# Feature folds and class folds moved between engines in a fused attention, channel-mix and Fourier kernel

## The edit

In the mix stage GpSimd now also does the second fold over features (even and odd, near minus far and near plus far), so that `x2f` reaches DRAM with both folds done: ten operations for a half instead of four, and four stores of single chunks instead of two of pairs. The order of GpSimd's work in a half changes a little. In the Fourier stage the mirror folds and the clearing of edges are gone, and a class fold touches three or two of the four chunks instead of all; all four class folds are on GpSimd. VectorE's token fold stands behind tile 4 instead of tile 1. The two buffers for `x2T` are swapped, and the load of the second batch's `x2T` is issued after the first store of `u`, instead of ahead of the stage. The product's operands are renumbered; the number of matmuls and their shapes stay.

```diff
 def fold_class(e, b, c):
...
-        far = x[:, :, HALF - first:HALF - first - count:-1]
-        e.tensor_tensor(fold[:, :, class_at[c]:class_at[c + 1]], x[:, :, first:first + count], far,
-                        ALU.subtract if c in (1, 2) else ALU.add).then_inc(odd_folded if c else even_folded, 1)
+        e.tensor_tensor(g_parts(fold, c), g_parts(x, c, slice(first, first + count)),
+                        g_parts(x, c, slice(HALF - first, HALF - first - count, -1)),
+                        ALU.subtract if c in (1, 2) else ALU.add).then_inc(class_done, 1)
-    def fold_edge(e, b, c):
...
-    def fold_mirror(e, b, c):
...
+        return x[:, 2:4, of] if c % 2 else x[:, 0:3, of]      # g_parts
 store_x2
-                sp.dma_start(x2f_dram[b, :, p::2, at], x2f[:, p]).then_inc(x2f_stored[p], DMA)
+                for s, k in (((1, 0), (0, 2)), ((2, 1), (3, 3)))[p]:
+                    sp.dma_start(x2f_dram[b, :, k, at], x2f[:, s]).then_inc(x2f_stored[p], DMA)
 sync engine, between the stages and in fourier
-        load_x2T(1)
-                if q == 0 and 1 <= b < B - 1:
+                if q == 0 and b < B - 1:
                     load_x2T(b + 1)
 vector engine, fourier
-                    if i == 1:
+                    if i == 4:
                         fold_tokens(dve, b + 1, 0)
-                    if i == 3:
-                        fold_class(dve, b + 1, 0)
-                    if i == 4:
-                        fold_edge(dve, b + 1, 0)
-                    if i == 5:
-                        fold_mirror(dve, b + 1, 0)
...
-                if not last and q == 0:
-                    fold_edge(dve, b + 1, 1)
-                    fold_mirror(dve, b + 1, 1)
 gpsimd
         def fold_features(m):
+            less, even, odd, far_even, far_odd = (x2f[:, s] for s in range(5))
+            pool.wait_ge(x2_made, 4 * m + 2)
             for p in range(2):
-                pool.wait_ge(x2_made, 4 * m + (2 * p + 2))
-                after(pool, x2f_stored[p], DMA * m)
-                pool.tensor_tensor(x2f[:, p, 0], x2o[:, 2 * p], x2o[:, 2 * p + 1], ALU.add)
-                pool.tensor_tensor(x2f[:, p, 1], x2o[:, 2 * p + p], x2o[:, 2 * p + 1 - p], ALU.subtract).then_inc(x2f_made, 1)
+                after(pool, x2f_stored[p], 2 * DMA * m)
+            pool.tensor_tensor(even, x2o[:, 0], x2o[:, 1], ALU.add)
+            pool.tensor_tensor(odd, x2o[:, 0], x2o[:, 1], ALU.subtract)
+            pool.wait_ge(x2_made, 4 * m + 4)
+            pool.tensor_tensor(far_even, x2o[:, 2], x2o[:, 3], ALU.add)
+            pool.tensor_tensor(far_odd, x2o[:, 3], x2o[:, 2], ALU.subtract).then_inc(x2f_step, 1)
+            pool.wait_ge(x2f_step, 2 * m + 1)
+            pool.tensor_tensor(less, even, far_even, ALU.subtract)
+            pool.tensor_tensor(even, even, far_even, ALU.add).then_inc(x2f_made, 1)
+            pool.wait_ge(x2f_made, 2 * m + 1)
+            pool.tensor_tensor(far_even, odd, far_odd, ALU.subtract)
+            pool.tensor_tensor(odd, odd, far_odd, ALU.add).then_inc(x2f_step, 1)
+            pool.wait_ge(x2f_step, 2 * m + 2)
+            pool.tensor_tensor(odd[0:1], x2o[0:1, 0], x2o[0:1, 1], ALU.subtract)
+            pool.tensor_tensor(far_even[0:1], x2o[0:1, 2], x2o[0:1, 3], ALU.subtract).then_inc(x2f_made, 1)
 fourier
                 fold_tokens(pool, b + 1, 1)
-                for c in range(1, CLS):
+                for c in range(CLS):
                     fold_class(pool, b + 1, c)
-                for c in range(2, CLS):
-                    fold_edge(pool, b + 1, c)
-                for c in range(2, CLS):
-                    fold_mirror(pool, b + 1, c)
```

More of the change, by code:

```diff
@@ L106, in build @@
     start.close()
-    stage_gap = sb(one, "stage_gap", [P, 512])
+    stage_gap = sb(one, "stage_gap", [P, 512 - HALF])
     x2o = sb(one, "x2o", [P, NC, HALF])
-    x2f = sb(one, "x2f", [P, 2, 2, HALF])
+    x2f = sb(one, "x2f", [P, 5, HALF])
     omu = sb(one, "omu", [P, 2, NC])
@@ L237, in build @@
     sum_done, diff_done2 = sem("sum_done"), sem("diff_done2")
-    even_folded, odd_folded = sem("even_folded"), sem("odd_folded")
-    even_ready, odd_ready = sem("even_ready"), sem("odd_ready")
+    x2f_step = sem("x2f_step")
+    class_done = sem("class_done")
     g_hi_done, g_lo_done = sem("g_hi_done"), sem("g_lo_done")
@@ L554, in fold_tokens, with g_parts @@
         near, far = x2fT[:, :, 0:HALF], x2fT[:, :, HALF:S]
[L555 to L558, removed]
+        after(e, class_done, CLS * b - (0 if g else 2))
         e.tensor_tensor(ed[:, g, :, 0:HALF], near, far, ALU.subtract if g else ALU.add).then_inc(diff_done2 if g else sum_done, 1)
-    def class_ready(e, b, c):
-        e.wait_ge(odd_ready if c > 1 else even_ready, 2 * b + c % 2 + 1)
+    def g_parts(x, c, of=None):
+        of = of or slice(class_at[c], class_at[c + 1])
+        return x[:, 2:4, of] if c % 2 else x[:, 0:3, of]
     def fold_class(e, b, c):
@@ L570, in fold_class @@
         count = class_at[c + 1] - class_at[c]
-        far = x[:, :, HALF - first:HALF - first - count:-1]
-        e.tensor_tensor(fold[:, :, class_at[c]:class_at[c + 1]], x[:, :, first:first + count], far,
-                        ALU.subtract if c in (1, 2) else ALU.add).then_inc(odd_folded if c else even_folded, 1)
-    def fold_edge(e, b, c):
-        e.wait_ge(*((odd_folded, 5 * b + c) if c else (even_folded, 3 * b + 1)))
-        e.memset(fold[0:1, 2 if c % 2 else 3, class_at[c]:class_at[c + 1]], 0.0).then_inc(odd_folded if c > 1 else even_folded, 1)
-    def fold_mirror(e, b, c):
[L580 to L587, removed]
+        e.tensor_tensor(g_parts(fold, c), g_parts(x, c, slice(first, first + count)),
+                        g_parts(x, c, slice(HALF - first, HALF - first - count, -1)),
+                        ALU.subtract if c in (1, 2) else ALU.add).then_inc(class_done, 1)
     def x_bank(q):
@@ L699, in load_x2T @@
             for c in range(NC):
-                sp.wait_ge(x2_stored[c], DMA * 2 * (b + 1))
+                sp.wait_ge(x2_stored[c], DMA * 2 * (B if b == 1 else b + 1))
             if b > 1:
                 sp.wait_ge(x_full, NT * (b - 1))
-            sp.dma_start((x2T_odd if b % 2 else x2T)[:], x2_dram[b]).then_inc(x2T_in[b % 2], DMA)
+            sp.dma_start((x2T if b % 2 else x2T_odd)[:], x2_dram[b]).then_inc(x2T_in[b % 2], DMA)
         def load_x2fT(b):
             for p in range(2):
-                sp.wait_ge(x2f_stored[p], DMA * 2 * (b + 1))
+                sp.wait_ge(x2f_stored[p], 2 * DMA * 2 * (b + 1))
             sp.dma_start(x2fT[:], x2f_dram[b]).then_inc(x2fT_in, DMA)
@@ L1093, in turn_x2 @@
                     mm = pe.transpose(x_bank(q)[0:TOK, c * P:(c + 1) * P],
-                                      (x2T_odd if b % 2 else x2T)[:, c, 2 * TOK * j + g:2 * TOK * (j + 1):2],
+                                      (x2T if b % 2 else x2T_odd)[:, c, 2 * TOK * j + g:2 * TOK * (j + 1):2],
                                       (flip if c % 2 else ident)[:])
@@ L1114, in features @@
                     middle = a == 0 and odd == 0
-                    mm = split3(y_bank(i)[0:rows, of], g_hi[:, 2 * odd, tok], g_lo[:, 2 * odd, tok],
+                    mm = split3(y_bank(i)[0:rows, of], g_hi[:, 2 * a + odd, tok], g_lo[:, 2 * a + odd, tok],
                                 feat_hi[:, a, 0, of], feat_lo[:, a, 0, of], True, not middle)
                     if middle:
-                        pe.matmul(y_bank(i)[0:rows, of], g_hi[:, 1, tok], feat_hi[:, 0, 1, of], start=False, stop=False)
-                        mm = pe.matmul(y_bank(i)[0:rows, of], g_lo[:, 1, tok], feat_hi[:, 0, 1, of], start=False, stop=True)
+                        pe.matmul(y_bank(i)[0:rows, of], g_hi[:, 2, tok], feat_hi[:, 0, 1, of], start=False, stop=False)
+                        mm = pe.matmul(y_bank(i)[0:rows, of], g_lo[:, 2, tok], feat_hi[:, 0, 1, of], start=False, stop=True)
                 mm.then_inc(y_full, 1)
@@ L1378, in split_fold @@
             after(act, y_full, TILES * b)
-            class_ready(act, b, c)
+            act.wait_ge(class_done, CLS * b + c + 1)
             act.copy(g_parts(g_hi, c), g_parts(fold, c)).then_inc(g_hi_done, 1)
@@ L1721, in gated @@
                 after(dve, x2_stored[c], DMA * m)
-                after(dve, x2f_made, 2 * m - (1 - c // 2))
+                after(dve, x2f_made, 2 * m)
                 dve.tensor_tensor(x2o[:, c], bank[c][:, 0:HALF], gate[:, c], ALU.mult).then_inc(x2_made, 1)
@@ L1852, in add_u @@
                 for p in range(2):
-                    dve.wait_ge(x2f_stored[p], DMA * 2 * B)
+                    dve.wait_ge(x2f_stored[p], 2 * DMA * 2 * B)
             x = x_bank(q)
@@ L2065, in fold_features @@
         def fold_features(m):
+            less, even, odd, far_even, far_odd = (x2f[:, s] for s in range(5))
+            pool.wait_ge(x2_made, 4 * m + 2)
             for p in range(2):
-                pool.wait_ge(x2_made, 4 * m + (2 * p + 2))
-                after(pool, x2f_stored[p], DMA * m)
```

(12 more changed lines are left out.)

## The computation

```python
def _moe2_ref(x, w_ch1, w_ch2):
    X = np.fft.fft(x, axis=1)          # over 576 tokens
    X = np.fft.fft(X, axis=2)          # over 512 features
    u = x + np.real(X)
    mu = np.mean(u, axis=-1, keepdims=True)
    var = np.mean((u - mu) ** 2, axis=-1, keepdims=True)
    un = (u - mu) / np.sqrt(var + 1e-06)
    return u + np.maximum(un @ w_ch1, 0.0) @ w_ch2

def reference(**inputs):
    # attention: exp(q - max) over features, exp(k - max) over tokens, q (k^T v)
    # channel mix: xk, xr = mixes of x with the token before it;
    #   sigmoid(xr @ w_r) * (max(xk @ w_k, 0) ** 2 @ w_v)
    x = _moe_ref(_attn_ref(q, k, v).transpose(0, 2, 1, 3).reshape(8, 576, 512), ...)
    return _moe2_ref(x, ...)
```

## Where the time went without the edit

| what | value |
|---|---|
| median of three runs | 1563.14 us (1562.39 to 1563.76) |
| profiled execution: time, span | 1557.48 us, 1555.7 us |
| granted TensorE clock, mean over the span | 0.998 of full speed |
| TensorE busy | 1507.4 us (97%) |
| VectorE busy | 906.4 us (58%) |
| ScalarE busy | 593.1 us (38%) |
| GpSimd busy | 480.8 us (31%) |
| Fourier stage, 655 to 797 us: TensorE, VectorE, GpSimd busy | 127.99, 129.75, 103.10 us of 142 |

### One profiled run, no edit

The page is one execution under the profiler, slowest core; times in us unless marked ns, Lnnn a source line. Parts: engine busy times, 40 slices in busy tenths (PEclk is TensorE's granted clock), DMA queues, the critical chain, the costliest instruction groups (busy, mean ns, idle before and its releaser), DMA issues.

```text
span 1555.7 us, 25385 instructions
## 1 busy us (share of the span) xinstructions
PE 1507.4 (97%) x9232; PEld 1357.4 (87%) x9232; DVE 906.4 (58%) x1620; ACT 593.1 (38%) x1108; POOL 480.8 (31%) x328
## 2 busy tenths in 40 slices
PE   4799999999999999998999999999999999999999
PEld 3799999999999999988888888888888888888887
DVE  6657464647464645389968677326842496226523
ACT  4565464645454555344434422223132223222121
POOL 3534242515151516588717323001210031002100
PEclk9999999999999999999999999999999999999999
DMA  9541415150505003287669975526562555246631
GB/s 197 123 109 45 111 42 117 35 121 30 121 30 121 30 30 92 94 309 261 207 203 347 379 252 197 178 95 230 176 230 95 202 192 188 95 149 216 200 124 68
DMA packets 197592, 235.18 MB, mean 151 GB/s; under 512 B 122565, under 2 KB 144262, under 8 KB 195462
## 3 DMA queue, kind: packets, MB, share of 16 engines
q1 hardware_dynamic: 196454, 234.09, 46.7%
q10 hardware_dynamic: 1056, 0.00, 0.0%
HBM read 173.23 MB, written 60.82 MB: 150 GB/s over the span
## 4 chain that ended last, share of the span: by engine, by line
PE 87%; DVE 8%; issue 2%; ACT 1%; SPq 1%; DMA 1%; DVEq 0%; POOL 0%; ACTq 0%
PE bank L332 27%; PE bank L334 26%; PE bank L333 26%; PE bank L927 2%; PE bank L954 2%; PE bank L1081 1%; PE bank L940 1%; DVE y_lo L1834 1%; PE bank L1093 1%; DVE kmix L1564 1%; DVE qmax L1616 1%; DVE kmix L1562 1%; DVE kmix L1566 0%; DMA x_scratch<-x2o 0%; ACT prev L1296 0%
## 5 line engine op out<-in xcount | busy, mean ns | idle before, releaser
L332 PE MATMUL bank<-ring,h_split 128*128 128x512 f32 x576 | 224.6, 390 | 0.0
L334 PE MATMUL bank<-ring,h_split 128*128 128x512 f32 x576 | 224.1, 389 | 0.0
L333 PE MATMUL bank<-ring,h_split 128*128 128x512 f32 x576 | 224.1, 389 | 0.0
L332 PE MATMUL bank<-uf,ring 128*128 128x512 f32 x512 | 201.7, 394 | 1.7 <-DVE uf L1904 1.7
L334 PE MATMUL bank<-uf,ring 128*128 128x512 f32 x512 | 199.6, 390 | 0.0
L333 PE MATMUL bank<-uf,ring 128*128 128x512 f32 x512 | 199.3, 389 | 0.0
L2184 POOL TENSOR_TENSOR unT<-unT 128x1024 f32<-128x1024 f32 x16 | 39.5, 2482 | 400.0 <-DVE uf L1972 305.7
L332 PE MATMUL bank<-sq_hi,wv_hi 128*128 128x288 f32 x512 | 160.8, 314 | 0.5 <-DVE sq_lo L1742 0.3
L332 PE MATMUL bank<-xk_hi,wk_hi 128*128 128x288 f32 x512 | 154.6, 302 | 6.6 <-DVE sq_lo L1742 4.8
L1747 DVE SCALAR_TENSOR_TENSOR bank<-bank,relu 128x288 f32<-128x288 f32 x128 | 59.2, 462 | 171.9 <-ACT relu L1336 171.7
L333 PE MATMUL bank<-xk_lo,wk_hi 128*128 128x288 f32 x512 | 152.0, 297 | 0.0
(11 more groups left out here) (218 smaller groups left out, 3536.4 us busy)
## 6 DMA issues: line engine op xcount, KB each, us to landing
ring<-w_scratch SPq DMA_DIRECT2D x176, 512.0 KB, 4.2
w_scratch<-ring SPq DMA_DIRECT2D x28, 512.0 KB, 5.1
kn<-in_k SPq DMA_DIRECT2D x64, 144.0 KB, 3.2
vn<-in_v SPq DMA_DIRECT2D x64, 144.0 KB, 3.6
x_scratch<-x2o SPq DMA_DIRECT2D x64, 144.0 KB, 2.0
x2f_scratch<-x2f SPq DMA_DIRECT2D x32, 288.0 KB, 2.7
x2fT<-x2f_scratch SPq DMA_DIRECT2D x8, 1152.0 KB, 7.8
un<-u_scratch SPq DMA_DIRECT2D x9, 1024.0 KB, 7.6
```

The lines of the kernel that those rows point to most:

```text
L332: nc.tensor.matmul(out_, l_hi, r_hi, start=first, stop=False)
L333: nc.tensor.matmul(out_, l_hi, r_lo, start=False, stop=False)
L334: return nc.tensor.matmul(out_, l_lo, r_hi, start=False, stop=last)
```

## Measured

The kernel now needs 1.2% more time.

The changed kernel took 1579.97 us (median of four runs, 1577.14 to 1581.64) against 1562.77 us for the kernel before beside it (1557.19 to 1563.76): a ratio of 1.0117, 95% interval 1.0092 to 1.0143. It is slower by about 17 us. The profiled execution after took 1581.64 us with a span of 1579.8 us; the one before took 1557.48 us at a mean granted clock of 0.998. Of the fourteen executions of the kernel before that were timed beside the experiments, six took 1557.1 to 1558.6 us at a granted clock of 0.997 or 0.998, and eight took 1563.3 to 1567.8 us at 0.989 to 0.992, so the trace before shows the quicker kind. The two traces therefore differ by 24.2 us, more than the medians.

What follows compares the result with a forecast made beforehand. The prediction took TensorE, busy for 97% of the span, to bound the kernel. It summed 1563.1 - 6.5 (Fourier stage) + 3 (crossing), with nothing for the mix stage, to about 1559.6 us, range 1555.8 to 1564.0 us.

Steps and rivals of the forecast that it cites:

- GpSimd has idle time in the mix stage for six more operations: Mix stage: GpSimd's idle time was to take the six added operations of every half, counted as nothing.
- The way to a slower kernel that it named: Crossing loses 5 us, later x2T load 2 us, VectorE 0.3 us in each of sixteen halves: about 1568 us; slower 0.11.
- The saving forecast for the Fourier stage: Fourier batches two to seven: 0.9 us saved in each, plus about 1 us where VectorE also normalises or splits weights: 6.5 us.
- The loss at the crossing: Between mix and Fourier stages: six more GpSimd operations before the last x2f store, about 5 us longer, 3 us counted lost.
- The stores did land faster: At the crossing: stores land faster without the second x2T load beside them, so only 3 of 5 us count as lost.

## Afterwards

### Why the prediction was wrong

The kernel was forecast 3.5 us faster, at 1559.6 us, and became 17 us slower by the medians. The main cause is in the mix stage: the change puts GpSimd's subtraction of the maxima of `q` (one operation of 2.76 us) ahead of the feature fold, where it meets VectorE's maximum over `k`. VectorE's instruction went from 1.72 to 3.98 us on average, TensorE waited 2.6 us on average in each of six batches instead of 0.2, its clock fell after three of these waits, and the stage ended 19.1 us later. Two runs show it: moving that operation alone in the kernel before cost as much (1582.3 us, the stage ending at 676.6 us), cutting it into six pieces in the changed kernel gave it all back (1559.2 us, the stage ending at 655.4 us), and in both the length of VectorE's instruction went with it (3.98 and 1.52 us). That 1559.2 us is close to the forecast does not confirm its sum: in the profile of that kernel the Fourier stage took 146.1 us, no less than in the changed kernel.

The step that failed is the one that said that GpSimd has idle time in the mix stage for six more operations, and counted nothing there, where the stage lost 19.1 us. Idle time it had: with the subtraction in pieces ahead of the fold, the six operations cost the stage nothing. But the change also reordered GpSimd's work, and the forecast asked only whether GpSimd would be done in time, not which VectorE instruction each of its operations would stand beside. The way to a slower kernel that it named, GpSimd's work slowing VectorE by 0.3 us a half, had the right kind of cause; the size was 2.3 us in one VectorE instruction a batch, because VectorE waited for what was left of GpSimd's long operation and for the short one behind it, and VectorE there stands right ahead of TensorE.

The Trainium skill's page "SBUF — State Buffer", section "Who interferes with whom", states that a VectorE instruction with two inputs in SBUF contends with a GpSimd instruction that reads SBUF. The same page of the Trainium skill, section "Summary: rules for kernel authors", states that of such a pair the second to issue fully blocks until the first has finished. The traces agree: VectorE's maximum waited out the rest of a 2.76 us operation, and with the same elements in six operations it took 1.52 us. They go further than the page where the maximum took 4.43 us, since it waited for GpSimd's next operation as well.

The old order would not have made room for the six operations either, so the forecast's nothing fails in both orders. With only the fold put ahead of the subtraction again, the kernel still took 1574.6 us and the stage ended 18.1 us later than before: VectorE's maximum was back at 1.72 us, but the subtraction came 5 us later behind the longer fold, ScalarE stood some 3.7 us for it in each of six batches, and TensorE 2.2 us.

The saving forecast for the Fourier stage, 6.5 us from moving the token fold behind tile 4 and the class folds off VectorE, was right where the clock held: in the kernel with the fold ahead of the subtraction, the six Fourier batches from the second to the seventh, each from its first rest of VectorE's to the next batch's, took 97.3 us, against 104.1 us before, 6.7 us less. TensorE's wait for VectorE's rests fell from 8.0 to 1.6 us.

The loss at the crossing, forecast as 3 us, was too small: the first Fourier batch took 24.4 us instead of 18.7, 5.7 us more. The delay itself was within the forecast, since VectorE's second `ds`, which TensorE's next token tile needs, came 2.2 us later after the end of the mix stage than before. The stores did land faster, as forecast, 3.0 us after the last fold operation instead of 6.2. The path was in part another one: beside the store, ScalarE stood 7.36 us in its queue for GpSimd's late class fold, with the copy that `ds` needs behind it, and this released `ds` last, by 0.8 us. What the sum left out is the clock: after TensorE's wait of 3.4 us it ran for 10.3 us at 1.2 GHz, half speed, which costs about 5 us by estimate. With the six operations left out of the last fold alone the 3.4 us went, and the median stayed (1575.4 against 1574.6 us), though two of five executions took 1568.3 and 1568.6 us; what brings the clock down at the crossing is open.

In the profiled run of the changed kernel a second fall, 17 us at 1.2 GHz in the fifth Fourier batch (23.0 us instead of 18.6), ate most of what the other batches had saved. In another profile with the same Fourier code, the one with the fold put ahead again, that batch took 16.8 us at full clock, so this second fall is not in every execution.

### What to carry to other kernels

When work moves on GpSimd, look for the VectorE instructions with both inputs in on-chip memory that it will now stand beside: here the price was the rest of the longer operation and the short one behind it, and cutting a 2.76 us operation into six brought the neighbour from 3.98 to 1.52 us. Idle time on an engine says that the work fits, not that it may stand anywhere: follow also who is next in the in-order queue of each engine that waits for the moved work. Count a wait of TensorE with the clock that follows it.

### What the hardware showed

- After a wait of TensorE of 0.69 us (at about 753 us, with TensorE busy for 9.55 of the 10 us ahead), the granted clock stood at 1.2 GHz for 17 us, though TensorE was busy for all of them. In the profile of the kernel with the fold ahead of the subtraction, the same wait of 0.69 us at the same place of the program, again behind 10 us with 9.55 busy, left the clock at 2.4 GHz (1.00 over the 16 us that followed). In the mix stage of the changed kernel, waits of 3.31, 2.46 and 2.44 us were followed by a fall, and three others of 2.46 to 2.50 us were not. So the length of the wait does not tell the two apart, and the traces do not show what does.
- GpSimd's two operations on a single partition (1x288) took 0.80 us each, as long as the quickest on 128 partitions of the same length (0.80 us): between these two shapes the number of partitions made no difference.
- One VectorE instruction waited for two GpSimd operations in turn: begun at 535.16, it ended 1.1 us after the second of them (537.72 to 538.52). The maximum before it, of the same size, took 1.21 us, so nearly all of its own work came after both.
